# Prelude of a fused attention and two-layer MLP kernel: another order of weight splits, values and first up products, and two evictions a pair

### Which function is being tuned?

```python
# attention: batch 4, 8 heads, 768 positions, head size 64, chunks of 32 queries
for c in range(nc):
    l_start, r_end = max(0, 32 * c - 16), min(S, 32 * c + 32 + 8)
    k_full = np.concatenate([mem_k, k[:, :, l_start:r_end]], axis=2)   # 8 memory keys in front
    v_full = np.concatenate([mem_v, v[:, :, l_start:r_end]], axis=2)
    scores = (1 / 8) * np.matmul(q_c, k_full.transpose(0, 1, 3, 2))
    a = softmax(scores)                       # minus the row's maximum, exp, over the sum + 1e-9
    out[:, :, c * 32:c * 32 + 32] = np.matmul(a, v_full)
x = out.transpose(0, 2, 1, 3).reshape(3072, 512)
# first MLP: w_in 512 x 2048, w_out 2048 x 512
h = x @ w_in
x = (np.maximum(h, 0) + alpha * np.minimum(h, 0)) @ w_out
# second MLP, same sizes
h = x @ w_in2
y = (h / (1 + np.exp(-1.702 * h))) @ w_out2
```

### Which lines change?

Five edits, all in the prelude. ScalarE splits weight block 0 between the first two exponentials and block 1 right behind the second, with blocks 2, 3 and 4 also moved forward. VectorE masks pair 2 before it normalises pair 1. TensorE scores pairs 2 and 3 earlier, moves chunk 1 of the collected blocks behind the values of pair 2, puts the values of pair 3 ahead of chunk 2, and has other counts of keep_clock (47 instead of 56 in all). The values of a pair now land with head e in partitions 64e to 64e+63 and all 384 columns, so a pair is evicted by two ScalarE copies and two VectorE subtractions instead of four and four. The empty lists LOWERED_BY_POOL and SCALED_BY_POOL go, with no instruction behind them.

```diff
@@ -91,9 +91,6 @@
 EARLY_LOADS = 9
 W_RING = 4
 W_PIECE = 256
-
-LOWERED_BY_POOL = ()
-SCALED_BY_POOL = ()
 
 
 def weights_at(i):
@@ -467,29 +464,8 @@
             pool.affine_select(out=ident[:, :], in_=ident[:, :], compare_op=ALU.not_equal, fill=1.0, base=0,
                                pattern=[[-1, P]], channel_multiplier=1).then_inc(ident_ready, 1)
 
-            def lower(n):
-                if n in LOWERED_BY_POOL:
-                    pool.wait_ge(shifted, n + 1)
-                    pool.tensor_tensor(by_row(n), by_row(n), each_row(pair_shift, n), ALU.add).then_inc(lowered, 1)
-
-            def scale(n):
-                if n in SCALED_BY_POOL:
-                    pool.wait_ge(inverted, n + 1)
-                    pool.tensor_tensor(by_row(n), by_row(n), each_row(pair_inv, n), ALU.mult).then_inc(probs_ready, 1)
-
-            lower(0)
-            lower(1)
-            scale(0)
-            scale(1)
-            split_weights(0)
-            lower(2)
-            split_weights(1)
-            lower(3)
-            scale(2)
-            split_weights(2)
-            scale(3)
-            split_weights(3)
-            split_weights(4)
+            for i in range(EARLY_LOW):
+                split_weights(i)
 
             def sum_unit(u, target, a, b, op, needs):
                 pool.wait_ge(unit_loaded, DMA * (u + 1))
@@ -595,9 +571,9 @@
             def take_early(n):
                 act.wait_ge(head_ready, n + 1)
                 for e in range(2):
-                    for b in range(2):
-                        last = act.activation(by_chunk(x_hi, n, e, b), by_head(early_bank[n % 2], e, b), ACT.Copy)
-                    last.then_inc(x_half_done, 1)
+                    half = slice(D * e, D * e + D)
+                    act.activation(x_hi[half, n, :], early_bank[n % 2][e][half, 0:TOK],
+                                   ACT.Copy).then_inc(x_half_done, 1)
 
             def take_pair(n, p, t):
                 act.wait_ge(head_ready, n + 1)
@@ -630,22 +606,22 @@
                     act.activation(y_out[:, c, :], p_y[c][:, 0:TOK], ACT.Copy).then_inc(y_taken, 1)
 
             exponentials(0, 0)
+            split_weights(0)
             exponentials(1, 1)
-            split_weights(0)
+            split_weights(1)
             copy_turned(0, 0, early=True)
             take_early(0)
+            exponentials(2, 2)
+            split_weights(2)
             copy_turned(1, 1, early=True)
             take_early(1)
-            split_weights(1)
-            exponentials(2, 2)
-            split_weights(2)
             exponentials(3, 3)
             split_weights(3)
             copy_turned(2, 2, early=True)
+            split_weights(4)
             take_early(2)
             copy_turned(3, 3, early=True)
             take_early(3)
-            split_weights(4)
             split_weights(5)
 
             def load_unit(u):
@@ -835,8 +811,6 @@
                                              op1=ALU.add).then_inc(masked, 1)
                 dve.wait_ge(masked, 2 * n + 2)
                 dve.tensor_reduce(pair_shift[:, p % 2, :], by_row(p), AX.X, ALU.max, negate=True).then_inc(shifted, 1)
-                if early and n in LOWERED_BY_POOL:
-                    return
                 dve.wait_ge(shifted, n + 1)
                 dve.tensor_tensor(by_row(p), by_row(p), each_row(pair_shift, p), ALU.add).then_inc(lowered, 1)
 
@@ -848,17 +822,15 @@
                                   ALU.add).then_inc(sum_guarded, 1)
                 dve.wait_ge(sum_guarded, n + 1)
                 dve.reciprocal(pair_inv[:, p % 2, :], pair_total[:, p % 2, :]).then_inc(inverted, 1)
-                if early and n in SCALED_BY_POOL:
-                    return
                 dve.wait_ge(inverted, n + 1)
                 dve.tensor_tensor(by_row(p), by_row(p), each_row(pair_inv, p), ALU.mult).then_inc(probs_ready, 1)
 
             def split_early(n):
                 for e in range(2):
+                    half = slice(D * e, D * e + D)
                     dve.wait_ge(x_half_done, 2 * n + e + 1)
-                    for b in range(2):
-                        last = dve.tensor_tensor(by_chunk(x_lo, n, e, b), by_head(early_bank[n % 2], e, b),
-                                                 by_chunk(x_hi, n, e, b), ALU.subtract)
+                    last = dve.tensor_tensor(x_lo[half, n, :], early_bank[n % 2][e][half, 0:TOK], x_hi[half, n, :],
+                                             ALU.subtract)
                 last.then_inc(x_part_done, 1)
 
             def split_x(t, chunks):
@@ -893,12 +865,12 @@
             mask_scores(0, 0, 0, early=True)
             mask_scores(1, 1, 0, early=True)
             normalise(0, 0, early=True)
+            mask_scores(2, 2, 0, early=True)
             normalise(1, 1, early=True)
             split_early(0)
-            mask_scores(2, 2, 0, early=True)
-            split_early(1)
             mask_scores(3, 3, 0, early=True)
             normalise(2, 2, early=True)
+            split_early(1)
             normalise(3, 3, early=True)
             split_early(2)
             split_early(3)
@@ -1140,11 +1112,13 @@
                 bank = early_bank[n % 2] if early else pair_bank
                 for c in range(CHUNKS):
                     b = c % 2
-                    cols = c // 2 * CHUNK
                     for e in range(2):
                         half = slice(D * e, D * e + D)
-                        last = pe.matmul(bank[e][D * b:D * b + D, cols:cols + CHUNK],
-                                         pair_raw[half, p, PV + c * D:PV + (c + 1) * D],
+                        if early:
+                            o = bank[e][half, c * CHUNK:(c + 1) * CHUNK]
+                        else:
+                            o = bank[e][D * b:D * b + D, c // 2 * CHUNK:(c // 2 + 1) * CHUNK]
+                        last = pe.matmul(o, pair_raw[half, p, PV + c * D:PV + (c + 1) * D],
                                          turned_of(p)[half, c * CHUNK:(c + 1) * CHUNK], start=True, stop=True)
                 last.then_inc(head_ready, 1)
 
@@ -1235,34 +1209,34 @@
                             gs_hi[:, j], gs_lo[:, j], down_done)
 
             pe.wait_ge(zeros_ready, 1)
-            keep_clock(12)
+            keep_clock(10)
             score(0, 0, early=True)
-            keep_clock(5)
+            keep_clock(4)
             score(1, 1, early=True)
             pe.wait_ge(ident_ready, 1)
-            keep_clock(14)
+            keep_clock(8)
+            score(2, 2, early=True)
+            keep_clock(6)
             turn(0, 0, early=True)
             keep_clock(3)
             values(0, 0, early=True)
-            keep_clock(3)
-            score(2, 2, early=True)
+            score(3, 3, early=True)
+            keep_clock(5)
             turn(1, 1, early=True)
             keep_clock(3)
             values(1, 1, early=True)
-            keep_clock(4)
+            keep_clock(8)
             up(0, 0, True, [0])
-            score(3, 3, early=True)
-            up(0, 0, True, [1])
-            keep_clock(12)
             up(0, 1, True, [0])
-            up(0, 1, True, [1])
             turn(2, 2, early=True)
             up(0, 2, True, [0])
             values(2, 2, early=True)
+            up(0, 0, True, [1])
+            up(0, 1, True, [1])
+            turn(3, 3, early=True)
             up(0, 2, True, [1])
-            turn(3, 3, early=True)
+            values(3, 3, early=True)
             up(0, 0, True, [2])
-            values(3, 3, early=True)
             up(0, 1, True, [2])
             up(0, 2, True, [2])
             up(0, 3, True, [0, 1, 2])
```

### Where does the old version spend its time?

The page is one execution under the profiler, slowest core; times in us unless marked ns, Lnnn a source line. Parts: engine busy times, 40 slices in busy tenths (PEclk is TensorE's granted clock), DMA queues, the critical chain, the costliest instruction groups (busy, mean ns, idle before and its releaser), DMA issues.

```text
span 1093.4 us, 21039 instructions
## 1 busy us (share of the span) xinstructions
PE 1080.4 (99%) x8312; PEld 977.3 (89%) x8312; DVE 696.5 (64%) x1014; ACT 406.6 (37%) x682; POOL 411.7 (38%) x320
## 2 busy tenths in 40 slices
PE   8999999999999999999999999999999999999997
PEld 6899999999999999999999988888888888888886
DVE  6655554555555555535635254778987698797778
ACT  4443333333333333333333145344354244344330
POOL 3562333333243333323326223455333273334234
PEclk9899999999999999999999999999999999999999
DMA  6550534545426426323243076666777666676545
GB/s 260 213 198 4 184 124 159 181 153 186 162 88 224 143 96 225 123 74 139 103 145 116 1 269 190 193 198 196 261 221 251 192 193 192 193 245 218 168 141 172
DMA packets 80213, 185.82 MB, mean 170 GB/s; under 512 B 5376, under 2 KB 9472, under 8 KB 80128
## 3 DMA queue, kind: packets, MB, share of 16 engines
q1 hardware_dynamic: 62976, 146.83, 41.0%
q10 hardware_dynamic: 17152, 37.75, 9.4%
HBM read 142.61 MB, written 41.94 MB: 169 GB/s over the span
## 4 chain that ended last, share of the span: by engine, by line
PE 94%; DVE 3%; issue 2%; POOL 1%; ACT 1%; POOLq 0%; DVEq 0%; ACTq 0%
PE p_y L1185 8%; PE p_h L1167 8%; PE p_y L1187 8%; PE p_y L1186 8%; PE p_h L1169 8%; PE p_h L1168 8%; PE p_y L1196 6%; PE p_y L1195 6%; PE p_y L1197 6%; PE p_h L1196 3%; PE p_h L1197 3%; PE p_h L1195 3%; PE p_score L1196 2%; PE p_turn L1196 2%; PE p_score L1197 2%; PE p_turn L1197 2%
## 5 line engine op out<-in xcount | busy, mean ns | idle before, releaser
L549 POOL TENSOR_TENSOR gs_lo<-hidden,gs_hi 128x1024 fp32r<-128x1024 f32 x60 | 154.3, 2575 | 274.0 <-ACT gs_hi L749 274.0
L458 POOL TENSOR_TENSOR g_lo<-g_raw,g_hi 128x384 fp32r<-128x384 f32 x112 | 121.6, 1086 | 307.8 <-ACT g_hi L624 307.8
L875 DVE TENSOR_SCALAR g_raw<-p_h,alpha_sb 128x384 f32<-128x384 f32 x124 | 76.2, 615 | 212.4 <-PE p_h L1169 210.5
L1185 PE MATMUL p_y<-g_hi,w_hi 128*128 128x384 f32 x512 | 176.0, 344 | 0.1
L1187 PE MATMUL p_y<-g_hi,w_lo 128*128 128x384 f32 x512 | 171.5, 335 | 0.0
L1186 PE MATMUL p_y<-g_lo,w_hi 128*128 128x384 f32 x512 | 171.1, 334 | 0.0
L1167 PE MATMUL p_h<-x_hi,w_hi 128*128 128x384 f32 x496 | 169.7, 342 | 0.0
L1169 PE MATMUL p_h<-x_hi,w_lo 128*128 128x384 f32 x496 | 165.9, 335 | 0.0
L1168 PE MATMUL p_h<-x_lo,w_hi 128*128 128x384 f32 x496 | 165.8, 334 | 0.0
L624 ACT ACTIVATE g_hi<-g_raw 128x384 fp32r<-128x384 f32 x128 | 67.5, 527 | 261.1 <-DVE g_raw L877 260.9
L1195 PE MATMUL p_y<-gs_hi,down_ring 128*128 128x512 f32 x336 | 130.9, 390 | 1.0 <-DVE rest L986 1.0
(11 more groups left out here) (148 smaller groups left out, 2008.3 us busy)
## 6 DMA issues: line engine op xcount, KB each, us to landing
up_ring<-pairs SPq DMA_DIRECT2D x84, 512.0 KB, 4.3
down_ring<-pairs SPq DMA_DIRECT2D x84, 512.0 KB, 4.3
pair_raw<-pair_qkv SPq DMA_DIRECT2D x28, 960.0 KB, 6.1
pairs<-pair_split ACTq DMA_DIRECT2D x16, 1024.0 KB, 5.0
pairs<-pair_split ACTq DMA_DIRECT2D x16, 768.0 KB, 3.6
w_ring<-weights SPq DMA_DIRECT2D x16, 512.0 KB, 3.9
w_raw<-halves ACTq DMA_DIRECT2D x16, 512.0 KB, 6.8
x<-y_out SPq DMA_DIRECT2D x32, 192.0 KB, 2.7
```

The source lines that it names most:

```text
L458: pool.tensor_tensor(g_lo[:, f % GRING, :], g_raw[:, f % 2, :], g_hi[:, f % GRING, :], ALU.subtract).then_inc(g_lo_done, 1)
L549: pool.tensor_tensor(gs_lo[:, j], source, gs_hi[:, j], ALU.subtract).then_inc(gs_lo_pool, 1)
L875: dve.tensor_scalar(g, h, 0.0, alpha_sb[:, f:f + 1], ALU.min, ALU.mult).then_inc(part_done, 1)
L1185: pe.matmul(o, w_hi[:, f, cols], g_hi[:, s, :], start=(f == 0), stop=False)
```

### What were the times without the change?

| what | value |
|---|---|
| time, median of 3 runs | 1092.46 us (1092.43 to 1092.63) |
| profiled execution: its time, its span | 1095.23 us, 1093.4 us |
| mean granted TensorE clock | 0.995 |
| PE busy | 1080.4 us (99% of the span) |
| DVE busy | 696.5 us (64%) |
| ACT busy | 406.6 us (37%) |
| POOL busy | 411.7 us (38%) |

### What did the forecast say?

The start of the first down product was taken to bound the kernel, with gains only before the first gate at 39.32 us. Sum -6.5 + 3.0 + 1.2 - 0.7 - 4.2 = -7.2, rounded down for contention: 1085.6 us, range 1083.0 to 1090.0.

### Did it help?

New time over old: 0.9981, so close to no change.

The kernel with the change takes 1091.04 us (median of 14 runs, 1090.44 to 1091.57) against 1092.59 us for the kernel before: ratio 0.9981, 95% interval 0.9974 to 0.9988. That is 1.55 us of the 6.9 us forecast.

A forecast was written before the change was run, and what follows sets the result against it.

The forecast's parts named there:

- The time is set by the start of the first down product: End of the prelude: from the first down product, at 46.56 us, TensorE is busy without a break and sets the end.
- Four evictions to two save 0.7 us: Last pair: two evictions and two subtractions of 384 columns instead of four of 192 save about 0.7 us.
- The first pair is delayed by 1.2 us: First pair: ScalarE's wait for block 1 and pair 2's score ahead of the first turn add about 1.2 us.
- The half-rate stretch goes, 4.2 us: Prelude TensorE: fewer holes remove most of some 9 us at granted clock 0.50, gaining 4.2 us.
- 6.5 us of GpSimd's weight work go, 3 us come in: Before the first gate: earlier block 1 split takes 6.5 us of w_lo work off the chain; pairs 2 and 3 add about 3.
- The strongest path to the other side: Prelude: late weight blocks keep TensorE's holes, clock halves from 20 us through the collected blocks; 1093 us; chance of slower 0.03.

### Why was the prediction wrong: a term taken from an execution longer than the median, and two costs that took back the reordering's gain?

**The main cause.** The reordering itself is worth about 5.2 us: with the old value layout put back and the first loads moved forward, the changed kernel takes 1087.18 us, 5.22 us below the kernel before. The change as made brings 1.55 us, because two of its own parts take back 3.7 us. The new layout of the values is one: the same 48 matmuls take 1.59 instead of 0.90 us, in each of four pairs, and putting the old layout back alone makes the kernel 2.0 us faster (1089.06 us), while the new layout alone makes the old kernel 1.9 us slower (1094.30 us). The first loads are the other: the keys of pair 2 and weight block 1, now needed ahead of the first pair's turn and copy, land late, and loading them earlier makes the changed kernel 2.6 us faster (1088.50 us). That this is a cost of the change, and not a gain that the old kernel could have had too, is read from the start of the first copy (12.17 us in the old kernel, 14.63 us in the changed one, 12.36 us with the loads forward); the old kernel with those loads was not run. And the largest single term of the miss, 4.2 us for a half-rate stretch, could not be gained, as the execution traced near the median (1092.73 us) has no such stretch.

**"The time is set by the start of the first down product."** Right. Between two executions near the medians it moved from 43.92 to 42.09 us, 1.83 us, and the spans differ by 1.8 us (1090.9 and 1089.1).

**"Four evictions to two save 0.7 us."** This step missed in its sign. The instructions do get cheaper on ScalarE (1.35 to 0.99 us a pair) and on VectorE (1.46 to 1.12 us), but the forecast costed only these readers of PSUM and took the 48 value matmuls as unchanged. They are 0.69 us a pair longer, and the layout as a whole costs 2.0 us. Nor was the last pair's saving on the chain: with the old layout the way from its values to the first gate operation is shorter by 0.69 us (4.84 against 5.53 us), all of what the matmuls cost, with nothing taken off for the dearer eviction, as TensorE goes on with the up products of earlier chunks meanwhile. With the old layout, issuing even chunks first and odd ones after also made the matmuls slow (48 in 1.39 us, and two started every 58 ns as in the new layout, against four in the old order), so the cost comes from returning to the same quarter of the array after one other matmul call instead of after three. The Trainium skill, TensorEngine Tiling (Array Packing), section Tiling Modes, says that different tiles can execute LdWeights and Matmul in parallel; the 0.90 us with four quarters in turn against 1.39 to 1.59 us with two agree with it.

**"The first pair is delayed by 1.2 us."** This is the delay of the first pair by ScalarE's wait for weight block 1 and by the score of pair 2 put ahead of the first turn. Right in kind, too small. In the old kernel the copy of the first turned pair started at 12.17 us, in the new one at 14.63 us, 2.5 us later. TensorE stood 2 us for the keys of pair 2, then ran six zeros matmuls at half rate, 2.09 us, in front of the turn, and ScalarE waited 3.75 us for block 1 in front of the copy. The wait for block 1 is the one that held the copy: with the old layout back the clock stayed full there, and the copy still started right behind the split of block 1, at 14.31 us. All of it reached the end: with the loads forward the copy starts 2.27 us earlier and the first down product 2.26 us earlier.

**"The half-rate stretch goes, 4.2 us."** Wrong in base and in size. The profile before was of an execution of 1095.23 us, and the forecast was made from the median of 1092.46 us. A profile of an execution of 1092.73 us has no such stretch and starts its first down product 2.64 us earlier. So nothing of it could be gained against the median, and even where it exists (at 28 to 38 us, 10 us and not 9) it costs 2.6 us, not 4.2: without it GpSimd's weight work holds the first down product at 43.92 us.

**"6.5 us of GpSimd's weight work go, 3 us come in."** The work left the chain, but the stretch named is not the only one. Splitting block 1 alone 4 us earlier brought 0.4 us, within its interval of nothing; as 1.4 us of idle time of open cause stands in that profile, it does not show what the first stretch is worth. In an execution of the old kernel near its median a second stretch of GpSimd, blocks 4 and 5, 6.29 us, follows the last eviction and ends at 40.8 us, and the last of the six up products ahead of the first down product starts right behind it (40.89 us). The change moves the split of block 4 ahead of the last two evictions, so that in the changed kernel the four VectorE gates behind the first up products set the start of the first down product (34.85 to 42.09 us). In the sum the two steps on clock and weights stood for 7.7 us, 4.2 of clock and 3.5 of weights; together they gave 5.2 us, and as the clock could give nothing against the median, the weights and the order gave more than forecast.

**The sum.** Forecast -6.5 + 3.0 + 1.2 - 0.7 - 4.2 = -7.2; measured -5.2 for the reordering without its two costs, +3.7 for the costs, -1.5 in all. Of the 5.7 us between, 2.5 are the clock and weight terms (4.2 of clock that could not be gained, less the 1.7 that weights and order gave beyond their 3.5) and 3.2 the two costs, counted as +0.5 and measured as +3.7. The strongest path to the other side (late weight blocks, and the clock falling earlier and staying low) came about in part: late blocks, and a half-rate stretch of 3 us at 12 to 15 us that did not last through the first four up products and cost at most some 0.1 us of the chain (TensorE reached the first values at 15.27 us, the copy that they need ended at 15.17 us).

### What carries over to other kernels?

When a layout change makes the readers of PSUM cheaper, cost the matmuls that write it as well: with small tiles, the order in which the quarters of the array are used can cost more than two evictions save (0.69 us against 0.35 us a pair here), and a saving counts only in the pairs whose eviction is on the chain (in the changed kernel one of the four). Before a term is taken from a profile, compare the profiled execution's own time with the median; a stretch that explains the difference is not there to be gained. Where an instruction is moved ahead in an in-order queue, look up when its transfer lands and move the load with it.

### What did the runs show of the hardware that was not expected?

- 48 matmuls (64x64 weights, 32 columns) at full clock took 0.90 us when consecutive calls used the four quarters of the array in turn, and 1.39 to 1.59 us when two quarters alternated: four started every 58 ns in the one case, two in the other. The recorded duration of a single one is the same in all (median 219 ns); only their spacing differs, so a table by instruction does not show it and the duration of the merged row does.
- In the changed kernel TensorE fell to half rate (granted clock 0.50 at 12 to 15 us) behind about 2.1 us of standing still; with the old layout back it stood for about 1.4 us at the same place (9.6 to 11 us) and stayed at full rate. How long it stood does not decide alone: two executions of the kernel before have the same hole of 1.7 us in front of the chunk products (25.12 and 24.66 us), and the clock fell in one and stayed full in the other.
- Ten us at half rate (28 to 38 us) moved the first down product by 2.6 us only; without them the chain ran through GpSimd's weight work instead (34.55 to 40.84 us).
